# Attention with transposes three and values four units behind the scores, sums sooner, loads reordered, query copies shared

### Which function is being tuned?

```python
def _attn_ref(q, k, v):                      # 2 batches, 8 heads, 768 positions, 64 wide
    k_sum = k.reshape(B, H, nb, block, D).max(axis=3)      # blocks of 32
    v_sum = v.reshape(B, H, nb, block, D).mean(axis=3)
    scores_l = scale * np.matmul(q, k.transpose(0, 1, 3, 2))
    mask_l = np.abs(pos[:, None] - pos[None, :]) < window  # 16
    scores_s = scale * np.einsum('bhsd,bhnd->bhsn', q, k_sum) + np.log(block)
    scores_all = np.concatenate([np.where(mask_l, scores_l, -1e9), scores_s], axis=-1)
    a = np.exp(scores_all - np.max(scores_all, axis=-1, keepdims=True))
    a = a / (np.sum(a, axis=-1, keepdims=True) + 1e-09)
    return np.matmul(a, np.concatenate([v, v_sum], axis=2))
...
def reference(**kwargs):
    x = attention, heads side by side        # 1536 tokens x 512
    h = x @ w_in                             # 512 x 2048
    g = np.where(h > 0.0, h, np.exp(np.minimum(h, 0.0)) - 1.0)
    x = g @ w_out                            # 2048 x 512
    return one expert of eight for each token of x, scaled by its gates
```

### What was edited?

- Key maxima are taken one unit sooner, and the value means of phases 1 to 3 one unit sooner.
- SyncE starts the first two weight loads and three value loads of the next phase ahead of its stop at `share_means(1)`, and three value loads and a query load ahead of `share_means(2)`.
- In unit 0 GpSimd copies keys before it waits for queries; in units 0 to 2 ScalarE copies the lower half of the queries.
- TensorE runs 20 matmuls on zeros before the first scores.
- Transposes run three units behind the scores, values four.
- The first exponentials of the feed-forward layer (`negative_exp(0)` on ScalarE, `activate(0)` on VectorE) stand inside the unit loop, and the splits of weight chunk `out 1` after the first `g` instead of before. Before the first `down` TensorE also waits for the last norms, transposes and outputs.

```diff
@@ tables of the schedule
-        KSUM_AT = {3: (0, 2), 4: (0, 3), 9: (1, 0), 10: (1, 1), 14: (1, 2), 15: (1, 3)}
-        MEANS_AT = {2: 0, 7: 1, 13: 2, 19: 3}
+        KSUM_AT = {2: (0, 2), 3: (0, 3), 8: (1, 0), 9: (1, 1), 13: (1, 2), 14: (1, 3)}
+        MEANS_AT = {2: 0, 6: 1, 12: 2, 18: 3}
+        WARM = 20
+        ACT_COPIES = 3
         VM_DIRECT = (1, 1, 1, 1)
         POOL_BEHIND = 4
+        TURN_BEHIND, AV_BEHIND = 3, 4
+        FIRST_CHAIN = UNITS + 1
         FIRST_UP = {UNITS - 1: 0, UNITS + 1: 1}
@@ SyncE, order of the loads
             load_q(2, 0)
+            for c in range(2):
+                load_w(c)
+            for u in range(2 * UPP, 2 * UPP + 3):
+                load_v(u)
             share_means(1)
-            for u in range(2 * UPP, 3 * UPP):
-                load_v(u)
+            load_v(2 * UPP + 3)
             load_k(1, 2)
             load_k(1, 3)
+            load_v(2 * UPP + 4)
             load_q(2, 1)
-            for c in range(2):
-                load_w(c)
+            load_v(2 * UPP + 5)
+            load_q(3, 0)
+            for u in range(3 * UPP, 3 * UPP + 3):
+                load_v(u)
             share_means(2)
-            load_q(3, 0)
-            for u in range(3 * UPP, UNITS):
+            for u in range(3 * UPP + 3, UNITS):
                 load_v(u)
             load_q(3, 1)
@@ GpSimd, window(u)
-                if at == 0:
+                if at == 0 and u > 0:
                     pool.wait_ge(q_in[h][piece], 16)
...
                 if u == 0:
                     pool.wait_ge(q_zero, 1)
-                for o in range(2):
+                    pool.wait_ge(q_in[h][piece], 16)
+                for o in range(1 if u < ACT_COPIES else 0, 2):
@@ TensorE
             def scores(i):
                 h, t = unit(i)
                 pe.wait_ge(kq_ready, i + 1)
+                if i < ACT_COPIES:
+                    pe.wait_ge(q_copied, i + 1)
...
-            for i in range(UNITS + 3):
+            def warm():
+                pe.wait_ge(warm_zero, 1)
+                for n in range(WARM):
+                    mm(VM[0:COLS, 0:COLS], probn[:, 0, 0, :], probn[:, 0, 0, :], True, True)
+
+            warm()
+            for i in range(UNITS + AV_BEHIND):
                 if i < UNITS:
                     scores(i)
                 if i in MEANS_AT:
                     means(MEANS_AT[i])
-                if 0 <= i - 2 < UNITS:
-                    turn_p(i - 2)
-                if 0 <= i - 3 < UNITS:
-                    values(i - 3)
+                if 0 <= i - TURN_BEHIND < UNITS:
+                    turn_p(i - TURN_BEHIND)
+                if 0 <= i - AV_BEHIND < UNITS:
+                    values(i - AV_BEHIND)
                 if i in FIRST_UP:
                     up(FIRST_UP[i])
@@ ScalarE
-            for i in range(UNITS + 2):
-                if 0 <= i - 2 < UNITS:
-                    copy_p(i - 2)
+            def copy_queries(u):
+                at = u * TILES * QT
+                act.activation(qb[0:D, u, :, 0, :].rearrange("p (j a) c -> p j a c", j=TILES),
+                               qd[0:D, 0, 0, :, at:at + TILES * QT].rearrange("p a (j c) -> p j a c", j=TILES),
+                               ACT.Copy).then_inc(q_copied, 1)
+
+            act.wait_ge(q_zero, 1)
+            act.wait_ge(q_in[0][0], 16)
+            for u in range(ACT_COPIES):
+                copy_queries(u)
...
+            for i in range(UNITS + TURN_BEHIND):
+                if 0 <= i - TURN_BEHIND < UNITS:
+                    copy_p(i - TURN_BEHIND)
+                if i == FIRST_CHAIN:
+                    negative_exp(0)
@@ VectorE
+            dve.memset(probn[:, 0, 0, :], 0.0).then_inc(warm_zero, 1)
...
-            for i in range(UNITS + 3):
+            for i in range(UNITS + AV_BEHIND):
                 if 0 <= i - 1 < UNITS:
                     add_eps(i - 1)
...
-                if 0 <= i - 4 < UNITS:
-                    keep_x(i - 4)
+                if 0 <= i - AV_BEHIND - 1 < UNITS:
+                    keep_x(i - AV_BEHIND - 1)
+                if i == FIRST_CHAIN + 1:
+                    activate(0)
```

More of the change, by code:

```diff
@@ L291, in build_kernel @@
             tb guess_step guess_ready table_ready idx_in gi_first gi_ready oi_ready wsplit_hi wsplit_lo xs_psum xs_high
-            xs_ready eh_done relu_act relu_dve et_psum hs_high hs_ready y_sb slot_done scale_ready cum_init""".split()
+            xs_ready eh_done relu_act relu_dve et_psum hs_high hs_ready y_sb slot_done scale_ready cum_init warm_zero q_copied""".split()
         (consts, cst_in, bf_in, k_copied, kq_ready, q_zero, ksum_done, ksum_ready, vm_done, vm_sb,
@@ L298, in build_kernel @@
          xs_psum, xs_high, xs_ready, eh_done, relu_act, relu_dve, et_psum, hs_high, hs_ready, y_sb, slot_done,
-         scale_ready, cum_init) = (sem(n) for n in names)
+         scale_ready, cum_init, warm_zero, q_copied) = (sem(n) for n in names)
         k_in = [[sem(f"k_in{b}{p}") for p in range(PAIRS)] for b in range(B)]
@@ L777, in down @@
                     pe.wait_ge(g_ready, F + 1)
+                    if F == 0:
+                        pe.wait_ge(p_norm, UNITS)
+                        pe.wait_ge(pt_sb, UNITS)
+                        pe.wait_ge(o_sb, UNITS - 1)
                     for j in range(GT):
@@ L968, in split_x, with negative_exp @@
                 high(x_hi[:, g, c, :], xT[:, g, 1, c, :], xs_split)
-            for i in range(UNITS + 2):
-                if 0 <= i - 2 < UNITS:
-                    copy_p(i - 2)
+            def copy_queries(u):
[7 more added lines that the diff above has]
+                copy_queries(u)
+            def negative_exp(F):
+                act.wait_ge(l1_done, F + 1)
+                if F >= 2:
+                    act.wait_ge(g_ready, F - 1)
+                act.activation(hexp[:, F % 2, :], HB[F % 2][:, :], ACT.Relu, scale=-1.0).then_inc(h_neg, 1)
+                act.wait_ge(h_neg, F + 1)
+                act.activation(hexp[:, F % 2, :], hexp[:, F % 2, :], ACT.Exp, scale=-1.0).then_inc(h_exp, 1)
+            for i in range(UNITS + TURN_BEHIND):
[3 more added lines that the diff above has]
+                    negative_exp(0)
                 if MEANS_AT.get(i) == 0:
@@ L1035, in _ @@
                 g, f = divmod(F, FC)
[L1036 to L1042, removed]
+                if F > 0:
+                    negative_exp(F)
+                if g == 0 and F > 0 and ("out", f + 1) in CHUNK_OF:
                     split_chunk(CHUNK_OF["out", f + 1])
@@ L1049, in _ @@
                 high(g_hi[:, F % 2, :], hexp[:, F % 2, :], g_high)
+                if F == 0:
+                    split_chunk(CHUNK_OF["out", 1])
                 if g == 0 and ("in", f + EARLY_IN) in CHUNK_OF:
@@ L1195, in _, with activate @@
                 ins.then_inc(ksum_ready, 1)
-            for i in range(UNITS + 3):
+            def activate(F):
+                dve.wait_ge(h_exp, F + 1)
+                dve.scalar_tensor_tensor(out=hexp[:, F % 2, :], in0=hexp[:, F % 2, :], scalar=-1.0,
+                                         in1=HB[F % 2][:, :], op0=ALU.add, op1=ALU.max).then_inc(g_full, 1)
+            for i in range(UNITS + AV_BEHIND):
                 if 0 <= i - 1 < UNITS:
@@ L1360, in _ @@
                 g, f = divmod(F, FC)
[L1361 to L1365, removed]
+                if F > 0:
+                    activate(F)
+                    if g == 0 and ("out", f + 1) in CHUNK_OF:
+                        split_chunk(CHUNK_OF["out", f + 1])
                 if F == LAST - 1:
```

### What does the profiler show before the change?

The page is one execution under the profiler, slowest core; times in us unless marked ns, Lnnn a source line. Parts: engine busy times, 40 slices in busy tenths (PEclk is TensorE's granted clock), DMA queues, the critical chain, the costliest instruction groups (busy, mean ns, idle before and its releaser), DMA issues.

```text
span 569.5 us, 10092 instructions
## 1 busy us (share of the span) xinstructions
PE 538.2 (94%) x3285; PEld 442.6 (78%) x3286; DVE 261.3 (46%) x575; ACT 258.1 (45%) x561; POOL 96.7 (17%) x194
## 2 busy tenths in 40 slices
PE   3887989999999999999999999999999999999994
PEld 3676777888888888888888888888778888887773
DVE  4765875445533114431312343669386222228611
ACT  1766886455643333343432424652384322238421
POOL 3447591000000000020000022003121121211001
PEclk9999999999999999999999999989999999999999
DMA  8544732323200000300000036422799211118100
GB/s 282 158 134 162 195 95 79 96 90 109 77 1 0 1 0 2 74 1 0 1 0 1 0 76 225 149 48 49 274 354 334 80 50 45 37 55 262 76 0 24
DMA packets 23833, 52.64 MB, mean 92 GB/s; under 512 B 3695, under 2 KB 3903, under 8 KB 23792
## 3 DMA queue, kind: packets, MB, share of 16 engines
q1 hardware_dynamic: 20720, 44.96, 25.5%
q0 software_dynamic: 3072, 7.15, 3.7%
HBM read 44.76 MB, written 7.14 MB: 91 GB/s over the span
## 4 chain that ended last, share of the span: by engine, by line
PE 84%; ACT 5%; DVE 3%; issue 3%; DMA 2%; SPq 1%; POOL 0%; DVEq 0%; ACTq 0%; POOLq 0%
PE bank L616 79%; ACT bank L937 2%; PE bank L819 2%; DMA stage<-in_w_in 1%; PE bank L786 1%; DVE wexp L1134 1%; ACT wexp L930 1%; PE bank L731 1%; DMA qd<-in_q 1%; PE bank L649 1%; DVE maxr L1147 1%; ACT vW L948 1%; DVE probn L1166 0%; SPq L341 0%; DVE nmax L1151 0%
## 5 line engine op out<-in xcount | busy, mean ns | idle before, releaser
L616 PE MATMUL bank<-x_hl,win_hi 128*128 128x512 f32 x384 | 119.2, 391 | 0.0
L1362 DVE SCALAR_TENSOR_TENSOR hexp<-hexp,bank 128x512 f32<-128x512 f32 x48 | 33.0, 688 | 143.4 <-ACT hexp L1041 143.4
L1039 ACT ACTIVATE hexp<-bank 128x512 f32<-128x512 f32 x48 | 28.8, 599 | 127.5 <-PE bank L616 127.5
L616 PEld LDWEIGHTS bank<-x_hl,win_hi 128*128 128x128 f32 x384 | 72.0, 188 | 16.5
L616 PE MATMUL bank<-wout_hi,g_hi 128*128 128x512 f32 x192 | 77.2, 402 | 0.0
L616 PE MATMUL bank<-wexp,xs_hi 128*128 (+1 forms) x240 | 75.7, 397 | 1.4 <-DVE wexp L1134 1.4
L616 PE MATMUL bank<-wout_lo,g_hi 128*128 128x512 f32 x192 | 75.9, 395 | 0.0
L616 PE MATMUL bank<-wout_hi,g_lo 128*128 128x512 f32 x192 | 75.4, 395 | 0.0
L616 PE MATMUL bank<-x_hl,win_lo 128*128 128x512 f32 x192 | 75.3, 392 | 0.0
L616 PE MATMUL bank<-wexp,hs_hi 128*128 (+1 forms) x240 | 59.6, 400 | 1.7 <-ACT hs_hi L930 1.7
L553 POOL DMA_INDIRECT token_of_place<-tok_id,place x12 | 12.3, 1028 | 279.5 <-DVE place L1283 276.7
(11 more groups left out here) (179 smaller groups left out, 755.3 us busy)
## 6 DMA issues: line engine op xcount, KB each, us to landing
estage<-in_w SPq DMA_DIRECT2D x40, 512.0 KB, 5.5
vW<-in_v SPq DMA_DIRECT2D x24, 192.0 KB, 5.2
stage<-in_w_in SPq DMA_DIRECT2D x16, 256.0 KB, 2.8
stage<-in_w_out SPq DMA_DIRECT2D x16, 256.0 KB, 2.6
kT<-in_k SPq DMA_DIRECT2D x8, 400.0 KB, 6.4
qd<-in_q SPq DMA_DIRECT2D x8, 384.0 KB, 7.0
x_rows<-xrow SPq DMA_DIRECT2D x2, 1026.0 KB
x_rows<-xrow_last SPq DMA_DIRECT2D x1, 1026.0 KB
```

The lines of the kernel that those rows point to most:

```text
L616: return pe.matmul(o, l, r, start=start, stop=stop, skip_group_check=True)
L1039: act.activation(hexp[:, F % 2, :], HB[F % 2][:, :], ACT.Relu, scale=-1.0).then_inc(h_neg, 1)
L1362: dve.scalar_tensor_tensor(out=hexp[:, F % 2, :], in0=hexp[:, F % 2, :], scalar=-1.0, in1=HB[F % 2][:, :], op0=ALU.add, op1=ALU.max).then_ ...
```

### How long did it take before?

| | |
|---|---|
| median of 3 runs | 569.15 us |
| the profiled execution's own time | 571.29 us |
| its span in the profile | 569.5 us |
| TensorE busy (matmul), whole span | 538.2 us (94%) |
| VectorE, ScalarE, GpSimd busy | 261.3, 258.1, 96.7 us |
| TensorE busy, 0 to 10 us | 0.89 us |
| TensorE busy, 10 to 80 us, by tens | 9.88, 7.58, 8.55, 8.40, 7.29, 9.39, 8.50 us |
| TensorE busy, 80 to 100 us | 9.82, 10.00 us |
| granted TensorE clock, mean | 0.995 of full |

### What was expected?

It took TensorE's waits in the attention stage, on GpSimd's copies, VectorE's norms and issue, as on the path to the end. Terms 0.9 + 2 + 3 + 1.6 = 7.5 us took 569.15 to 561.7 us, range 558.5 to 565.5.

### Faster or slower?

About level: a run takes 0.47% less time than it did.

The changed kernel takes 566.71 us (median of 12 runs, 565.71 to 569.02) against 569.31 us before (568.47 to 571.31): 2.6 us less. The ratio is 0.9953, 95% interval 0.9938 to 0.9968. The forecast was 561.7 us.

What follows compares the result with a forecast made beforehand.

Steps and rivals of the forecast that it cites:

- The waits named issue: TensorE's issue gaps in the attention stage, such as 1.45 us in the means at 33.08 us, counted as kept.
- The first scores 0.9 us sooner: Start of attention: keys copied first and ScalarE taking one query half start the first scores about 0.9 us sooner.
- 2 us by the matmuls on zeros: First units' score matmuls: twenty matmuls ahead save 0.85 us in each of two units, half in the third, 2 us together.
- The warm matmuls cost 0 on the path: Before the first scores: matmuls on zeros run while nothing else is ready, so they cost 0.
- 3 us on the norms: TensorE's waits on VectorE's normalised scores: transposes three units behind take away about 3 of 5.4 us.
- 1.6 us from the key maxima: Later TensorE waits on GpSimd: key work one unit sooner clears 1.6 us.
- Nothing from the order of the loads: SyncE's weight and value loads in the attention stage: the sum had no term for their new order.
- 0 for the later drain: End of attention: pipeline drains one unit later, but first feed-forward steps stand between, so 0.
- The strongest way to slower: Means stall on value loads, later drain holds back the second layer by 3 us: 572.6 us; slower had chance 0.03.

Runs made afterwards that it cites:

- both single edits: Changed kernel with a tiny exponential ahead of ScalarE's query wait and 5 matmuls of 480 columns on zeros for 20 of 120: 564.93 us, ratio 0.9925.

### Why was the prediction wrong?

The way was right, the size was not: 7.5 us were forecast, 2.6 us (569.31 to 566.71) measured. Two steps failed at the cost of time, and a third had no term at all.

- The start was to come 0.9 us sooner and came 0.4 us later, because a table load on ScalarE moved behind the arrival of the queries. This is the main cause of the shortfall as far as the measured times show one: with the load ahead of that wait the kernel took 565.46 us against 567.53 us, 2.1 us less.
- The waits named issue were counted as kept, and the matmuls on zeros as free. But TensorE now reaches a certain point of its instruction stream 4.7 us sooner (means of two profiles), ahead of the packet that brings its next instructions. It stood there 2.22 and 2.40 us in two profiles, and 3.4 and 6.8 us of half clock followed or began in the wait; the kernel before lost 1.45 and 0.29 us there and no clock. This is the largest loss in the traces, but not in the medians. With the 20 small matmuls on zeros replaced by 5 long ones, which take about the same time but put 60 fewer instruction records in front, the wait was 0.55 us, no half clock followed, and unit 8's scores began at 30.4 instead of 33.4 and 35.8 us; yet the kernel took 565.89 us, a ratio of 0.9944 to the kernel before against 0.9953 and 0.9963, which is not clear of the noise.
- Half clock was in no term. The mean granted clock, which every run lists, averages 0.991 over the changed kernel's 22 runs and 0.996 over 52 runs of the kernel before. An estimate from the unrounded means: 0.0051 of 567 us, so up to 2.9 us of TensorE's time at full clock, less what of it fell on idle time; that this much went to the clock is not shown.

What gave the 2.6 us are the later transposes, and with less certainty the loads: with the transposes and values back at two and three units behind the scores the kernel took 569.84 us, as long as before (569.67 us).

The stage by stretches, means of two profiles each:

| stretch | before | changed | difference |
|---|---|---|---|
| to the first scores | 9.53 | 9.97 | +0.4 |
| unit 0 to unit 3 | 7.70 | 6.11 | -1.6 |
| unit 3 to unit 8 | 17.21 | 18.54 | +1.3 |
| unit 8 to unit 23 | 45.21 | 39.82 | -5.4 |
| unit 23 to the first w_out product | 11.43 | 13.61 | +2.2 |
| to the first w_out product, in all | 91.07 | 88.03 | -3.0 |

- **The first scores 0.9 us sooner: wrong.** The sum took the copies of GpSimd and left out what ScalarE needs before its first instruction of that kind. Its table load of 1.28 us had run at 1.17 us, unseen; behind the wait for the queries it ran at 7.87 us, and the first scores came 0.4 us later instead. With a tiny exponential in front of the wait the load ran at 1.17 us again and the first scores came at 8.89 us; four of that kernel's five runs were faster than all ten of the changed kernel on the same chip. The Trainium skill, page "ScalarE: Activation LUTs", section "What ACT_TABLE_LOAD costs", gives about 1283 ns for it, and the trace agrees (1.28 us).
- **2 us by the matmuls on zeros: right in place, somewhat less in size, little or nothing in the end.** Unit 0's scores took 1.05 instead of 1.90 us, and units 0 to 3 took 5.7 and 6.5 us with the zeros against 7.4 us without: 1.0 to 1.7 us, not 2. Without the zeros the kernel took 567.71 us against 567.53 us with them (1.0 us more by the ratios, within the noise). "The warm matmuls cost 0 on the path" is a step that failed: nothing else was ready, but their 80 extra records in TensorE's stream bring it to the late instruction block sooner. With them it was there at 26.8 and 27.9 us and waited for a packet that landed at 27.8 and 28.9 us; without them it was there at 30.9 us and did not wait.
- **3 us on the norms: about right.** TensorE's waits on them fell from 5.4 and 5.0 us to 1.2 and 0.7 us, and with the lags put back the kernel took 569.84 us against 569.67 us before. The lags thus carry about what the whole change gained, part of it perhaps by way of the wait for instructions, which was 3.11 us in that kernel's profile.
- **1.6 us from the key maxima: not tested by itself.** The two 0.8 us waits on GpSimd at units 6 and 12 are gone; a new one of 0.83 us stands at unit 3, whose queries are copied only when the second query load is there.
- **Nothing from the order of the loads: wrong, as it seems, and in the good direction.** In the kernel before ScalarE stood 4.76 us (3.3 us in the second profile) in the middle of its exponentials for the first weight chunk, sent for only at 43.2 us. The chain of waits showed that load, and the sum passed over it. Sent for at 23.7 us it is there in time. With loads and means put back the kernel took 569.26 us against 567.53 us (intervals of the ratios overlap), and in its profile units 8 to 23 took 43.7 us against 39.8 us. Loads and means were not put back one by one.
- **0 for the later drain: wrong by about 1 us.** Of the 2.2 us behind unit 23, 1.3 us are one unit's transposes and values that used to stand before it (0.60 and 0.69 us). The rest is idle: 0.28, 0.28 and 0.78 us in front of the last values and the first w_out product.
- **The strongest way to slower** named late value loads at the means. They exist (0.3 to 0.4 us at the second means), and they grow at the means of the third phase, at 42 to 45 us, once TensorE comes there without the long wait: 1.7 us without the zeros, 1.8 us with the long ones, each with 3.4 us of half clock behind it. This is why the lead of 3 to 5 us that the long ones bring at unit 8 is gone at unit 14 (49.6 us against 49.5 and 51.1 us).

The parts do not add up. Undoing the lags takes the whole gain away, undoing the loads and means most of it by the median; undoing the zeros takes 0.2 us. With the late table load and the instruction wait both mended, the gain on 569.49 us is 4.3 us by the ratio (0.9925), and it was already 0.9929 with the table load alone; the rest up to 7.5 us lies in value loads, half clock and the drain, in shares that no run here separates.

What stays open: how much the half clock costs the median. Mending the instruction wait did not bring the clock back: the runs with the few long matmuls average 0.991 too, as the fall only moved to 46 us. Among the 12 runs of the changed kernel, the three with a mean granted clock of 0.985 to 0.987 took 568.6 to 569.0 us, and the four fastest (565.7 to 566.0 us) had 0.990 to 0.993; but one with 0.993 took 569.0 us too. Open too is what sets the time at which the packet of instructions lands. The transfer engines are full around it (share 0.95 to 1.03 from 26 to 30 us), but no kernel was run with loads taken away.

### What carries over to other kernels?

Look at what an engine does before its first useful instruction (here a table load) before putting a wait in front of it: that was the mend that moved the time most clearly, 2.1 us by the median. A wait on TensorE without a semaphore can be a wait for instructions: count its records, and compare the end of the wait with the packets of the instruction queue. Matmuls that only wake TensorE put records in front of everything behind them, so try a few long ones in place of many short ones; here this took the wait away but showed no clear gain in time. A lead won in one stage is worth nothing if the next loads are late for it, and before a sum counts a load order as neutral, look for an engine that stands for a load in the middle of its stream. And look where the profiled execution lies among its kernel's runs before reading small differences between two profiles.

### What did the runs show of the hardware?

Waits for instructions. TensorE stood 0.29 to 3.11 us before record 705 of its stream in nine profiles, and the record began 1.20 to 1.45 us behind the landing of a packet of 16384 bytes on the instruction queue; in the tenth, without the zeros, it came there 1.55 us behind the landing and did not wait.

Half clock behind a wait. The granted clock of TensorE fell to half for 3.4 us or twice that behind waits of 2.2 to 3.1 us in five profiles (2.22, 2.40, 2.74 and 3.11 us for instructions, 2.4 and 2.6 us for the first copies, once both kinds in one profile), and behind waits of 1.7, 1.8 and 1.25 us for values, each with smaller waits close to it. The kernel before had waits of 1.45 and 1.3 us and kept its clock, so the length of one wait alone does not tell. The Trainium skill, page "TensorE: Matmul & The Clock Gate", section "What's actually happening", states that activity releases the throttle and that idleness brings it back. By that, the trace agrees in these places. It does not in another: in three profiles the clock fell to half for 3.4 us in the middle of a stream without idle time. A stretch of 5 us of the kernel before:

```profile
375.00:380.00 5.00, 5.00 (x23) 4.30 (x23) 4.36 (x16) 3.50 (x6) 0.00 (x0) 0.66 0.02 3
```

TensorE is busy for all of it, and its clock is 0.66 of full on the mean. The same fall stands near 370 us in the kernel with few long matmuls on zeros and in the one with both single edits, and in none of the other seven profiles; what causes it no run here shows. The first microseconds are not to be read from this column: it says 1.00 up to 10 us, while unit 0's eight matmuls took 1.90 us without the zeros and 1.05 us with them. The trace's first record of the clock, at full, stands at 14.0, 15.0 and 14.9 us in the three profiles without the zeros, whose first matmul comes after 9 us, and at 4.9 to 7.8 us in the seven with them.
